# Attention by whole batches of four head pairs, with per-head products in tiles of the array

### Which function is being tuned?

```python
def _attn_ref(r, k, v, w, u):
    B, H, S, D = r.shape                                  # 4, 8, 768, 48
    state = np.zeros((B, H, D, D), dtype=np.float32)
    for t in range(S):
        kt, vt, rt, wt = (k[:, :, t], v[:, :, t], r[:, :, t], w[:, :, t])
        cur = np.einsum('bhd,bhe->bhde', u[None] * kt, vt)
        y[:, :, t] = np.einsum('bhd,bhde->bhe', rt, state + cur)
        state = wt[:, :, :, None] * state + np.einsum('bhd,bhe->bhde', kt, vt)

def _moe_ref(x, w_in, w_out):                             # d_model 384, d_ff 2048
    h = x @ w_in
    return (h * np.clip(h + 3.0, 0.0, 6.0) / 6.0) @ w_out

def _moe2_ref(x, w_gate, w_val, w_out, rms_g):            # d_ff 1536
    xn = x / np.sqrt(np.mean(x * x, axis=-1, keepdims=True) + 1e-06) * rms_g
    g = xn @ w_gate
    return (g / (1.0 + np.exp(-g)) * (xn @ w_val)) @ w_out
```

### What does the change do?

Attention goes by groups: all four pairs of one batch in one chunk, 24 groups in all. VectorE scans, multiplies, masks and updates the state for a whole group in one or two instructions; reciprocals stay one for each pair. On TensorE the scores are one matmul for each head, 48 rows deep, the two heads of a pair on different rows of the array and into different banks. The keys are transposed without the last decay, which is applied to the state afterwards. The state sums are one matmul for each head, 48 columns wide. The outputs come transposed at once: the values (padded to 64 columns for each head) are the weights, the 128 scores or decayed queries stream, and the two heads use different columns of the array. So the transposes of the outputs, `y_add`, `bv_mul`, `rdb_copy` and `kd_mul` are gone. ScalarE writes the bonus onto the diagonal of `att` ahead of the mask. Features 48 to 63 and 112 to 127 of a slice of `xs` come from the fourth pair, moved there by six small DMAs a group (`move_y3`); the rows of `w_in` are permuted to match on the host. The queries' product moves from GpSimd to VectorE. A group takes four of the 16 slices of a pass: MEET (outputs of this group, scores of the next), SUMS, and two for the reciprocals. Two groups run ahead of the first pass. In the first half pass half of the weight splits go from GpSimd to VectorE, and SyncE's queue loads the pieces of the weights, in step with the slices. The middle passes, loops before, are unrolled. The first slice of a pass is multiplied ahead of the last `down` of the pass before.

```diff
+        half_a = {0: [(SUMS, 0)], 1: [(INV1, 0)], 2: [(INV2, 0)], 3: [(MEET, 1)], 4: [(SUMS, 1)], 5: [(INV1, 1)],
+                  6: [(INV2, 1)], 7: [(MEET, 2)], 8: [(SUMS, 2)], 9: [(INV1, 2)], 10: [(INV2, 2)],
+                  12: [(MEET, 3)], 13: [(SUMS, 3)], 14: [(INV1, 3)]}
 ...
+        def cycles(c):
+            steps = {0: [(INV2, c * B - 1)]}
+            for b in range(B):
+                for phase in (MEET, SUMS, INV1, INV2):
+                    steps.setdefault(4 * b + 1 + phase, []).append((phase, c * B + b))
+            return steps
 ...
+            def move_y3(g, par):
+                sp.wait_ge(s_x1lo, 2 * (g + 1))
+                cols = slice(batch(g) * C, (batch(g) + 1) * C)
+                for j in range(2):
+                    for k in range(KT):
+                        rows = slice(HI2 * j + D, HI2 * (j + 1))
+                        sp.dma_start(xs[rows, par, :, k, cols].bitcast(F32), y3[HI2 * j + GAP * k:HI2 * j + GAP * (k + 1), :, :].bitcast(F32)).then_inc(s_x1mv, 16)
 ...
+            def fill_bonus(g, part):
+                q = slot(g)
+                if part == 0:
+                    act.wait_ge(s_bonus, g + 1)
+                    need(act, p_y, g - 1)
                 for j in range(2):
+                    for p in range(2 * part, 2 * part + 2):
+                        last = act.activation(att[:, q, j, p, :], ident[:, :], ACT.Copy, scale=bonus[:, q, 2 * p + j:2 * p + j + 1])
+                        last.then_inc(s_fill, 1)
 ...
+            def copy_keys(g):
+                act.wait_ge(p_kt, g + 1)
+                act.activation(kiT[:, :, :], key_bank(g)[:, 0:PAIRS * DP].rearrange("p (a d) -> p a d", a=PAIRS),
+                               ACT.Copy).then_inc(s_kiT, 1)
 ...
+            def x1_hi(g, par):
+                b = batch(g)
+                act.wait_ge(p_y, g + 1)
+                need(act, s_x1mv, MOVE_INCS * g)
+                act.activation(y3[:, 0, :], y_bank(g)[:, KT * C:], ACT.Copy).then_inc(s_x1hi, 1)
                 act.activation(x_par(par, 0)[:, :, b * C:(b + 1) * C],
+                               y_bank(g)[:, 0:KT * C].rearrange("p (k t) -> p k t", k=KT), ACT.Copy).then_inc(s_x1hi, 1)
 ...
+            def prep_scan(g):
+                q = slot(g)
+                landed(dve, ldD, g, 2, 1)
+                need(dve, s_ki, g - 1)
+                state_taken(dve, g - 2)
+                dve.tensor_tensor_scan(*(t.rearrange("p a t -> p (a t)") for t in (cum[0:DP, q, :, :], dec[0:DP, q, :, :],
+                                                                                  first1[0:DP, :, :])), 1.0,
                                        ALU.mult, ALU.add).then_inc(s_cum, 1)
 ...
+            def prep_inv(g, part):
+                q = slot(g)
+                if part == 0:
+                    dve.wait_ge(s_cum, g + 1)
+                    need(dve, p_sc, g - 1)
+                    keys_taken(dve, p_kt, g - 2)
+                for p in range(2 * part, 2 * part + 2):
+                    dve.reciprocal(ki[0:DP, q, p, :], cum[0:DP, q, p, 1:C1]).then_inc(s_inv, 1)
 ...
+            def mask_scores(g):
+                dve.wait_ge(p_sc, g + 1)
+                dve.wait_ge(s_fill, H * (g + 1))
+                for j in range(2):
+                    dve.copy_predicated(att[:, slot(g), j, :, :],
+                                        mask[:, :].bitcast(I32).unsqueeze(1).broadcast_to([P, PAIRS, C]),
+                                        score_banks(g)[j][:, :].rearrange("p (a t) -> p a t", a=PAIRS)).then_inc(s_mask, 1)
 ...
+            def update_state(g):
+                n, q, b = g, slot(g), batch(g)
+                dve.wait_ge(p_st, n + 1)
+                units = slice(b * PAIRS, (b + 1) * PAIRS)
+                sums = sum_bank(g)[:, 0:PAIRS * D].rearrange("p (a d) -> p a d", a=PAIRS)
                 for j in range(2):
                     rows, cols = slice(HI2 * j, HI2 * j + D), slice(j * D, (j + 1) * D)
+                    if is_first(g):
+                        dve.tensor_tensor(state[rows, units, cols], sums[rows, :, :],
+                                          cum[rows, q, :, C:C1].broadcast_to([D, PAIRS, D]),
+                                          ALU.mult).then_inc(s_state, j + 1)
+                    else:
+                        dve.tensor_tensor(state[rows, units, cols], sums[rows, :, :], state[rows, units, cols],
+                                          ALU.add).then_inc(s_state, 1)
+                if not is_first(g):
+                    dve.wait_ge(s_state, STATE_INCS * n + 2)
+                    dve.tensor_tensor(state[0:DP, units, :], state[0:DP, units, :],
+                                      cum[0:DP, q, :, C:C1].broadcast_to([DP, PAIRS, W2]), ALU.mult).then_inc(s_state, 1)
 ...
+            def scores(g):
+                q, n = slot(g), g
+                pe.wait_ge(s_rd, n + 1)
                 pe.wait_ge(s_ki, n + 1)
+                state_taken(pe, 1 if g == 2 else g - 2)
+                for p in range(PAIRS):
+                    for j in range(2):
+                        rows = slice(HI2 * j, HI2 * j + D)
+                        last = pe.matmul(score_banks(g)[j][:, p * C:(p + 1) * C], ki[rows, q, p, :], rd[rows, q, p, :],
+                                         start=True, stop=True)
+                last.then_inc(p_sc, 1)
 ...
+            def keys(g):
+                q, n = slot(g), g
+                if g >= 2:
+                    pe.wait_ge(s_x1lo, 2 * n)
+                for p in range(PAIRS):
+                    last = pe.transpose(key_bank(g)[:, p * DP:(p + 1) * DP], ki[0:DP, q, p, :], ident[0:DP, 0:DP])
+                last.then_inc(p_kt, 1)
 ...
+            def sums(g):
+                q, n = slot(g), g
+                pe.wait_ge(s_kiT, n + 1)
+                pe.wait_ge(s_mask, 2 if g < 2 else 2 * n + 3)
+                for p in range(PAIRS):
+                    for j in range(2):
+                        rows = slice(HI2 * j, HI2 * j + D)
+                        last = pe.matmul(sum_bank(g)[rows, p * D:(p + 1) * D], kiT[:, p, rows], val[:, q, 2 * p + j, 0:D],
+                                         start=True, stop=True)
+                last.then_inc(p_st, 1)
 ...
+            def outputs(g):
+                q, n = slot(g), g
+                landed(pe, ldV, g, 1)
+                pe.wait_ge(s_mask, 2 * (n + 1))
+                if g >= 2:
+                    keys_taken(pe, s_kiT, g)
+                if not is_first(g):
+                    state_taken(pe, g - B)
+                need(pe, s_x1lo, 2 * n)
+                for p in range(PAIRS):
+                    for j in range(2):
+                        last = pe.matmul(y_bank(g)[HI2 * j:HI2 * (j + 1), p * C:(p + 1) * C], val[:, q, 2 * p + j, :],
+                                         att[:, q, j, p, :], start=True, stop=is_first(g), skip_group_check=True)
+                    if not is_first(g):
+                        for j in range(2):
+                            last = pe.matmul(y_bank(g)[HI2 * j:HI2 * j + D, p * C:(p + 1) * C],
+                                             state[0:DP, batch(g) * PAIRS + p, j * D:(j + 1) * D], rd[0:DP, q, p, :],
+                                             start=False, stop=True, skip_group_check=True)
                 last.then_inc(p_y, 1)
 ...
-            def transpose_y(c, b):
-                pe.wait_ge(s_y, c * B + b + 1)
-                if yT_bank(c, b) is not ps_y:
-                    need(pe, s_x1lo, c * B + b)
-                for k in range(KT):
-                    last = pe.transpose(yT_bank(c, b)[:, k * P:(k + 1) * P], y_sb[:, k * P:(k + 1) * P], ident[:, :])
 ...
+            def attention(phase, g):
+                nxt = g + 1
+                if phase == MEET:
+                    outputs(g)
+                    if nxt < GROUPS:
+                        scores(nxt)
+                if phase == SUMS:
+                    if has_state(g):
+                        sums(g)
+                    if has_state(nxt):
+                        keys(nxt)
 ...
+            scores(0)
+            keys(0)
+            outputs(0)
+            sums(0)
+            scores(1)
+            keys(1)
+            outputs(1)
+            sums(1)
+            pe.wait_ge(s_kiT, 2)
+            for f in range(NF1):
+                up(0, f, 0)
```

More of the change, by code:

```diff
@@ L48 @@
 NEWTONS = 3
-URING = 4
+GROUPS = NCH * B
+C1 = C + 1
+GAP = 16
+MOVE_INCS = 16 * 2 * KT
 GRING = 4
@@ L159, in need, with slot, batch, is_first @@
                 eng.wait_ge(s, count)
[L161 to L202, removed]
+        def slot(g):
+            return g % 2
+        def batch(g):
+            return g % B
+        def is_first(g):
+            return g < B
+        def has_state(g):
+            return g < GROUPS - B
+        STATE_INCS = 3
+        def state_taken(eng, g):
+            need(eng, s_state, STATE_INCS * (min(g, GROUPS - B - 1) + 1))
+        def keys_taken(eng, s, g):
```

(115 more changed lines are left out.)

585 lines of the change are left out of this document (233 added, 352 removed).

### What does the profiler show before the change?

The page is one execution under the profiler, slowest core; times in us unless marked ns, Lnnn a source line. Parts: engine busy times, 40 slices in busy tenths (PEclk is TensorE's granted clock), DMA queues, the critical chain, the costliest instruction groups (busy, mean ns, idle before and its releaser), DMA issues.

```text
span 1050.5 us, 15044 instructions
## 1 busy us (share of the span) xinstructions
PE 1017.2 (97%) x5100; PEld 851.5 (81%) x5100; DVE 609.0 (58%) x1121; ACT 410.9 (39%) x913; POOL 303.4 (29%) x335
## 2 busy tenths in 40 slices
PE   4879999999999999999999899999999999999998
PEld 4779998888888888888888688888888888888887
DVE  7776977666665766666559646437337346345332
ACT  4454555444443544444364521322312322312222
POOL 5574544433444444344333400100100101101000
PEclk9999999999999999999999999999999999999999
DMA  8543232212211221220042300100100000000000
GB/s 209 145 122 83 69 88 80 68 46 75 66 47 45 80 63 45 75 67 22 0 139 87 125 18 1 61 0 8 51 0 30 30 0 30 30 0 0 31 1 30
DMA packets 30674, 56.87 MB, mean 54 GB/s; under 512 B 2736, under 2 KB 21168, under 8 KB 30640
## 3 DMA queue, kind: packets, MB, share of 16 engines
q1 hardware_dynamic: 20848, 43.06, 14.7%
q10 hardware_dynamic: 9792, 13.37, 4.4%
HBM read 46.60 MB, written 9.83 MB: 54 GB/s over the span
## 4 chain that ended last, share of the span: by engine, by line
PE 82%; DVE 9%; issue 3%; ACT 3%; POOL 1%; DMA 1%; ACTq 0%; DVEq 0%; POOLq 0%; SPq 0%
PE bank L825 29%; PE bank L809 14%; PE bank L811 14%; PE bank L810 14%; PE bank L865 3%; PE bank L895 3%; DVE ki L538 2%; PE bank L886 2%; PE bank L891 1%; DVE cum L530 1%; DVE act_g L590 1%; DVE w_dn L597 1%; PE bank L904 1%; PE bank L872 1%; DVE state L559 1%
## 5 line engine op out<-in xcount | busy, mean ns | idle before, releaser
L825 PE MATMUL bank<-gs,w_dn 128*128 128x512 f32 (+1 forms) x1656 | 385.1, 378 | 2.4 <-POOL gs L721 2.4
L825 PEld LDWEIGHTS bank<-gs,w_dn 128*128 128x128 f32 x1656 | 290.0, 190 | 55.0 <-POOL gs L721 3.9
L809 PE MATMUL bank<-xs,w_up 128*128 (+2 forms) x603 | 236.1, 392 | 0.5 <-DVE act_g L590 0.5
L811 PE MATMUL bank<-xs,w_up 128*128 (+2 forms) x603 | 226.3, 375 | 0.0
L810 PE MATMUL bank<-xs,w_up 128*128 (+2 forms) x603 | 225.8, 374 | 0.0
L721 POOL TENSOR_TENSOR gs<-act_g,gs 128x512 fp32r<-128x512 f32 (+1 forms) x112 | 128.7, 1149 | 263.1 <-ACT gs L415 263.0
L672 DVE TENSOR_TENSOR act_u<-act_u,bank 128x512 f32<-128x512 f32 x72 | 49.5, 687 | 150.2 <-ACT act_u L481 150.2
L809 PEld LDWEIGHTS bank<-xs,w_up 128*128 128x128 f32 x603 | 114.4, 190 | 25.9 <-DVE act_g L590 1.5
L811 PEld LDWEIGHTS bank<-xs,w_up 128*128 128x128 f32 x603 | 113.9, 189 | 21.0
L810 PEld LDWEIGHTS bank<-xs,w_up 128*128 128x128 f32 x603 | 114.4, 190 | 19.3 <-issue 1.4
L407 ACT ACTIVATE act_u<-bank,half 128x512 f32<-128x512 f32 (+1 forms) x112 | 69.7, 623 | 126.8 <-PE bank L811 120.9
(11 more groups left out here) (75 smaller groups left out, 1234.3 us busy)
## 6 DMA issues: line engine op xcount, KB each, us to landing
inT<-in_wrkT SPq DMA_DIRECT2D x48, 288.0 KB, 4.9
inN<-in_vrkN SPq DMA_DIRECT2D x24, 576.0 KB, 4.2
raw<-in_w_out ACTq DMA_DIRECT2D x28, 192.0 KB, 2.4
x_dram<-xo SPq DMA_DIRECT2D x6, 768.0 KB, 3.3
x<-x_dram SPq DMA_DIRECT2D x6, 768.0 KB, 4.4
out<-xo SPq DMA_DIRECT2D x5, 768.0 KB, 3.3
raw<-in_w_in ACTq DMA_DIRECT2D x16, 192.0 KB, 3.6
raw<-in_w_gate ACTq DMA_DIRECT2D x12, 192.0 KB, 2.5
```

The source lines that it names most:

```text
L809: pe.matmul(dst, w_hi, x_hi, start=first, stop=False)
L811: last = pe.matmul(dst, w_lo, x_hi, start=False, stop=end)
L825: last = pe.matmul(ps_o[m][:, tok], w[:, wp, m * P:(m + 1) * P], gs[:, f % GRING, xp, tok], start=f == 0 and a == 0, stop=f == nf - 1 and ...
```

### How fast was the old version?

| | |
|---|---|
| time, median of 3 | 1051.79 us |
| profiled execution | 1052.23 us, span 1050.5 us |
| TensorE matmul (PE) busy | 1017.2 us (97%), 5100 instructions |
| TensorE weight loads (PEld) busy | 851.5 us (81%) |
| VectorE (DVE) busy | 609.0 us (58%) |
| ScalarE (ACT) busy | 410.9 us (39%) |
| GpSimd (POOL) busy | 303.4 us (29%) |
| chain that ended last | PE 82%, DVE 9%, issue 3%, ACT 3% |
| memory traffic | 56.87 MB, 54 GB/s on average |

### Did it help?

The edit saved 2.4% of the run time.

The changed kernel takes 1026.75 us (median of 4 runs, 1025.81 to 1029.42), against 1051.98 us before (1051.7 to 1052.19) on the same chip: a ratio of 0.9764, 95% interval 0.9745 to 0.9784. It is 25 us faster. The profiled execution has a span of 1025.7 us.

The account below looks back on a forecast made before the run. TensorE was taken to bound the kernel beside the passes. From 1051.98 us, 23 us off for overlapping heads and 9 us off for an earlier first pass gave 1020 us, between 994 and 1060.

Parts of the forecast that it names:

- What bounds the kernel: Beside the passes TensorE is busy 99.71 of 100 us, so only work taken from it, or the start, moves the end.
- The cause of the gain: In attention beside the passes, two heads on separate rows or columns of TensorE's array overlap, taking work from TensorE.
- The price without overlap: Attention of a pair on TensorE: 1.82 us one after another, about 1.95 with surplus, against 1.50 before.
- way to the other side: Heads do not overlap in attention: each unit costs 0.4 us more, 32 us; about 1075 us; chance of slower 0.18.
- surplus of 0.15 us a pair: Attention on TensorE: time the rows before leave beyond the record prices, added again to the changed pair's 1.82 us.
- The size of the overlap: Attention beside the passes: full overlap takes 0.4 us from each of some 80 units, 31 us; 23 us was taken.
- The discount: Three quarters of full overlap's 31 us, 23 us, since edges between kinds of tile and pairs of records overlap imperfectly.
- The start: Before the first pass, VectorE's narrow scans, products and masks shrink: the first pass comes 9 us earlier.
- The first half pass: ScalarE and VectorE, nearly full with weight splits there, may give some time back; no size, left to the range.

### Why was the prediction right, and where its terms were off?

The prediction was 1020 us, 994 to 1060, and faster; the kernel took 1026.75 us for 1051.98. The range and the direction held, and so did the reason given for the direction: TensorE limits the passes, and two heads at once in different parts of its array take work from it. That the number came so close is luck. The gain in the passes with attention was about twice the forecast (44 us for 23; the four full ones went from 364.1 to 325.0 us, the second half pass from 63.5 to 58.4), the start gained about half of its term (5 us for 9), and the first half pass, which had no term, gave 25 us back.

**What bounds the kernel.** Right. Attention runs beside matmuls of the feed-forward block, and TensorE is busy 99.7 of 100 us there before and 100 of 100 after. A full pass beside a chunk of attention took 91.0 us before and 82.8 us after.

**The cause of the gain: two heads at once in different parts of the array.** Right, and shown. With only the order of the same matmuls changed, so that most neighbours fell on the same part, the kernel took 1063.06 us in place of 1026.75, and a full pass 91.1 us in place of 82.8. The whole gain of a full pass is in the overlap.

**The price without overlap.** Too high. The prediction's way to the other side was that the heads do not overlap, each pair of heads costs 0.4 us more, and the kernel takes about 1075 us. With the order swapped a full pass took 91.1 us for 91.0 before, where 16 pairs at 0.4 us would be 6 us more. Some records still overlapped in that run, so a form with no overlap at all was not measured (by the 0.5 us that it lost less a group than expected, an estimate, it would be 2 us a pass dearer). That the run was slower than the kernel before comes from its first half pass (82.4 us for 55.1), not from dearer attention. One price in the sum was plainly too high: the prediction gave a record of the state sums 0.10 us, as for the old ones with 112 or 128 weight columns; with 48 weight columns it took 0.045 us. Its surplus of 0.15 us a pair does not come out of its own prices either: 1.50 less 2 x 0.22 and 9.75 x 0.10 is 0.09 us.

**The size of the overlap.** Too small. The prediction took full overlap as worth 0.4 us a pair, 31 us, and three quarters of it, 23 us. A pair got 0.51 us cheaper (91.0 to 82.8 us for 16 of them). The discount was not needed: in outputs, scores and sums alike two records start 0.007 us apart, so a record of 128 columns takes 0.055 us for 0.11. And the sums' records, at half of 0.045 us instead of half of 0.10, are 0.11 us a pair below the prediction's price; this closes the gap between 0.4 and 0.51. The last full pass gained more, 91.1 to 77.2 us. The state sums and key transposes of the last chunk, which nobody needs, are no longer made there, nor the scores of a next group; the prediction had not seen this.

**The start.** 9 us were forecast, and 5 came: the first product starts at 39.4 us in place of 44.5. TensorE waits 7.7 us for the last of the six small moves. With two buffers and two queues for them the pass started 3 us earlier, so they hold up to 3 of the 4 us that are missing; the rest was not looked for.

**The first half pass.** This is the term that failed. The prediction knew it as something that "may give some back" and gave it no number; it gave back 25.2 us (55.1 to 80.3 us), as much as the whole net gain. It also named a reason, full engines, that is not the main one: from 30 to 60 us VectorE was busy for 14 of 30 us, ScalarE for 9 and GpSimd for 9. The main cause is the order of the loads in SyncE's queue. There a weight piece stands behind loads of attention data, and these wait for VectorE to free a buffer that is needed only two groups later; for 9.4 us no weight piece is issued (49.34 to 58.77 us), and the same comes four more times. With the weight loads ahead of them in the same queue, nothing else changed, the kernel took 1009.04 us; with them on ScalarE's queue, 1007.69 us. That is 18 to 19 us of the 25. How full the engines are explains little more: with the low parts of the weights all on GpSimd again, and the moves shared, it took 1003.35 us for 1005.95 with the moves alone, and the intervals overlap. The last 4 us of the half pass (59.3 for 55.1) stay open.

**The lower clock.** It rises when the weights come in time, so it is not a cause of its own, but it very likely carries a part of the loss. Over the first half pass the granted clock was 0.97 before and 0.78 after, and 0.87 with the weight loads put first in their queue. Of the 18.4 us by which that shortened the half pass, 7.6 are TensorE being busy less for the same 414 matmul records, and 10.8 are waits that went. Matmuls without readers raised the clock only from 30 to 60 us, from 0.64 to 0.85, and to 0.81 over the half pass; the time stayed at 1028.47 us. So more clock in the first 30 us buys nothing while the weights come late. What the clock alone would give in the rest was not separated from the waits.

**The state sums in column tiles.** Made per pair again, the kernel took 1027.55 us: no difference that can be measured. What the shorter matmuls save, 0.28 us a group, is mostly spent on going from one kind of tile to another, 0.16 us.

The fastest version, with the weight loads on ScalarE's queue, shared moves and all low parts on GpSimd, takes 1003.35 us, 0.9539 of the time before and 23 us less than the changed kernel.

### What carries over to other kernels?

When loads with different urgency share one issuing queue, go through it in order and ask of each wait what stands behind it: a prefetch that waits for its buffer holds up the load that the next slice needs. A gain in the steady part of a kernel says nothing about its start: give the start a number of its own, from who issues what there. Before paying more columns and more instructions for tiles of the array, make sure that neighbours in program order fall on different tiles; swapping two loops cost 36 us here. And compare stage by stage: the total of the swapped version (11 us slower than before) hid that its steady passes were no slower at all.

### What did the runs show of the hardware that was not expected?

- Float32 matmuls on different halves of the array overlap fully though each leaves two records. On column halves a record of 128 columns took 0.055 us, 0.11 us with neighbours on the same half. On row halves (scores, 48 rows deep) two records start 0.007 us apart and the next two 0.11 us later, which is 0.055 us each too. The whole group's 1.16 us (1.71 us in the other order) is longer than 16 x 0.055 us because the last record alone lasts 0.27 us. The Trainium skill, TensorEngine Tiling (Array Packing), Key Properties, has tiles that work independently; the trace agrees for columns and for rows.
- The old records of 48 streamed columns with 128 weight columns took 0.10 us each, and so did 96 streamed columns with 112 weight columns (0.77/8 us when the sums were made per pair). With 48 weight columns a record of 48 streamed ones took 0.045 us without overlap, and half of it with it.
- Going from the feed-forward products to narrow tiles took 0.32 us to the next start where it took 0.22 us to full-width sums, and so did going from outputs to scores (235.06 to 235.38 us in the swapped run).
- TensorE's granted clock fell where it idled: 0.64 in a stretch with 14.79 of 30 us busy, so a mix of its full level (2.4 GHz) and the half of it (1.2 GHz). After a wait of 7.74 us the first slice ran at the lower level: a matmul of 256 columns follows the next in 0.21 us (40.20, 40.41, 40.62 us). At the full level it is 0.12 us (61.65, 61.77, 61.89 us with the weight loads put first).
